# Order of the gathered rows and the returned intermediate rows in the expert slots of a fused attention and mixture-of-experts kernel

## The diff under test

In loop slots the high and the low part of the gathered rows of slot k+2 are taken before those of the first half of the returned h of slot k+1. In an expert's last slot TensorE turns h's first half first, makes two of the four steps of the second half's down products, and only then turns the gathered rows; ScalarE and VectorE follow that order, with the split of the gathered rows one weight piece later.

```diff
                 first_down(k, e, par)
                 if e + 1 < E:
+                    turn_h(e + 3, 0)
+                    pe.wait_ge(hl_done, 2 * k + 2)
+                    down(par, range(ET // 2, ET // 2 + 2))
                     turn_rows(k + 2)
-                    turn_h(e + 3, 0)
-                second_down(k, par)
-                if e + 1 < E:
+                    down(par, range(ET // 2 + 2, ET))
                     turn_h(e + 3, 1)
+                else:
+                    second_down(k, par)
...
                 read_h(k + 1, 1)
+                hi_of_x(k + 2)
                 hi_of_moved(k + 1, 0)
-                hi_of_x(k + 2)
                 hi_of_moved(k + 1, 1)
...
-                split_next(3, 5)
+                split_next(3, 6)
+                hi_of_h(e + 3, 0)
+                split_next(6, 7)
                 hi_of_x(k + 2)
-                split_next(5, 6)
-                hi_of_h(e + 3, 0)
-                split_next(6, 8)
+                split_next(7, 8)
                 hi_of_h(e + 3, 1)
...
                 turn_blocks(k + 1, 1)
+                lo_of_x(k + 2)
                 lo_of_moved(k + 1, 0)
-                lo_of_x(k + 2)
                 finish(k)
...
                 split_next(0, 6)
+                lo_of_h(k + 1, 0)
+                split_next(6, 7)
                 lo_of_x(k + 2)
-                split_next(6, 7)
-                lo_of_h(k + 1, 0)
                 split_next(7, 8)
                 finish(k)
```

## The computation

```
x = dense(attention(q, k, v))            # 4608 rows of 512
out = x.copy()
rows with x @ w_skip > 0: e = argmax(x @ w_gate), p = softmax weight of e
    h = relu(x_row @ w1[e])              # 512 -> 1024
    out_row = x_row + p * (h @ w2[e])    # 1024 -> 512
```

## Baseline

| | |
|---|---|
| time, median of 3 | 1337.75 us (1336.61 to 1339.53) |
| profiled execution: own time, span | 1342.62 us, 1340.9 us |
| granted TensorE clock, mean | 0.994 |
| TensorE busy | 1295.5 us, 97% |
| VectorE, ScalarE, GpSimd busy | 949.1, 778.4, 365.1 us |
| DMA h_turned<-wide on the chain that ended last | 9% |

### Profiler output for the unedited kernel

One profiled execution on the slowest core, in us unless ns is written; L12 is line 12 of the kernel. 1 busy time (PEld: TensorE's weight loads), 2 busy tenths in 40 slices (PEclk: granted clock), 3 DMA queues, 4 the chain that ended last, 5 costly groups with the idle time before them and its releaser, 6 DMA issues.

```text
span 1340.9 us, 20842 instructions
## 1 busy us (share of the span) xinstructions
PE 1295.5 (97%) x6778; PEld 1137.5 (85%) x6778; DVE 949.1 (71%) x2345; ACT 778.4 (58%) x1735; POOL 365.1 (27%) x330
## 2 busy tenths in 40 slices
PE   9999999999999999999999999999988889999997
PEld 8998999999998989999999989898776767777776
DVE  5767979797887979797987979776576563443543
ACT  4676758576776758586776758556475441121321
POOL 6223334232323334242323324102211111111111
PEclk9999999999999999999999999999999999999999
DMA  7431313131311313131311312137377544334322
GB/s 280 163 132 57 110 41 107 40 115 35 118 48 52 111 36 111 40 107 44 105 57 55 111 37 95 50 128 230 112 223 255 201 132 128 122 117 135 115 94 97
DMA packets 88459, 145.65 MB, mean 109 GB/s; under 512 B 13128, under 2 KB 42056, under 8 KB 88240
## 3 DMA queue, kind: packets, MB, share of 16 engines
q1 hardware_dynamic: 44496, 88.98, 20.0%
q10 hardware_dynamic: 37760, 41.95, 9.7%
q0 software_dynamic: 6112, 13.56, 3.2%
HBM read 109.63 MB, written 37.56 MB: 110 GB/s over the span
## 4 chain that ended last, share of the span: by engine, by line
PE 78%; DMA 9%; DVE 5%; ACT 3%; issue 2%; ACTq 1%; POOL 0%; DVEq 0%; POOLq 0%
PE h_ps L792 30%; PE y_ps L807 29%; DMA h_turned<-wide 9%; PE h_ps L904 7%; PE pair_ps L773 3%; PE y_ps L918 2%; PE pair_ps L755 2%; DVE wide L1496 1%; DVE rows_t_lo L1483 1%; PE t_ps L762 1%; ACTq L1180 1%; ACT weights_hi L1034 1%; ACT rows_t_hi L1186 1%; DVE rows_t_lo L1503 1%; DVE weights_lo L1356 1%
## 5 line engine op out<-in xcount | busy, mean ns | idle before, releaser
L792 PE MATMUL h_ps<-rows_t_hi,weights_lo 128*128 128x384 f32 (+1 forms) x772 | 261.0, 338 | 0.2 <-DVE rows_t_lo L1316 0.2
L792 PE MATMUL h_ps<-rows_t_hi,weights_hi 128*128 128x384 f32 (+1 forms) x772 | 260.2, 337 | 0.0
L792 PE MATMUL h_ps<-rows_t_lo,weights_hi 128*128 128x384 f32 (+1 forms) x772 | 258.9, 335 | 0.0
L1383 DVE SCALAR_TENSOR_TENSOR products<-scratch,wide 128x512 f32<-128x512 f32 x297 | 238.9, 804 | 7.4
L807 PE MATMUL y_ps<-weights_hi,g_lo 128*128 128x512 f32 x576 | 228.5, 397 | 1.2 <-DVE g_lo L1362 1.0
L807 PE MATMUL y_ps<-weights_lo,g_hi 128*128 128x512 f32 x576 | 226.5, 393 | 0.0
L807 PE MATMUL y_ps<-weights_hi,g_hi 128*128 128x512 f32 x576 | 225.7, 392 | 0.0
L1109 ACT ACTIVATE scratch<-h_ps 128x384 f32<-128x384 f32 x192 | 94.6, 493 | 221.1 <-PE h_ps L792 219.6
L1362 DVE TENSOR_TENSOR g_lo<-scratch,g_hi 128x384 fp32r<-128x384 f32 x192 | 123.8, 645 | 82.3 <-ACT g_hi L1034 79.2
L792 PEld LDWEIGHTS h_ps<-rows_t_hi,weights_lo 128*128 128x128 f32 x772 | 145.1, 188 | 12.2 <-DVE rows_t_lo L1316 4.4
L792 PEld LDWEIGHTS h_ps<-rows_t_lo,weights_hi 128*128 128x128 f32 x772 | 145.0, 188 | 7.2
(11 more groups left out here) (195 smaller groups left out, 2614.7 us busy)
## 6 DMA issues: line engine op xcount, KB each, us to landing
qk_raw<-in_qk SPq DMA_DIRECT2D x60, 512.0 KB, 3.5
expert_raw<-in_w ACTq DMA_DIRECT2D x30, 512.0 KB, 5.4
expert_raw<-in_w SPq DMA_DIRECT2D x22, 512.0 KB, 5.7
h_turned<-wide ACTq DMA_DIRECT2D x40, 256.0 KB, 3.0
wide<-h_turned ACTq DMA_DIRECT2D x40, 256.0 KB, 2.8
out<-scratch SPq DMA_DIRECT2D x12, 768.0 KB, 3.7
x_rows<-scratch SPq DMA_DIRECT2D x12, 768.0 KB, 5.7
v_raw<-in_v SPq DMA_DIRECT2D x66, 128.0 KB, 2.0
```

What stands on the lines that cost most here:

```text
L792: mm = pe.matmul(h_ps[f % 2][:, begin:end], w[:, f // PAIR, kt, fs], x[:, z, kt, begin:end], start=kt == 0 and n == 0, stop=kt == KT - 1 a ...
L1383: dve.scalar_tensor_tensor(products[:, :], x2_sb[:, t, :], 1.0, gate_w[:, e, :], ALU.mult, ALU.mult, accum_out=logits[:, t, e:e + 1]).then ...
```

## On the chip

Run time went down by 0.91%.

The kernel after takes 1326.05 us (median of 4 runs, 1323.71 to 1328.21), against 1338.23 us for the kernel before in the same comparison: ratio 0.9909, 95% interval 0.9889 to 0.993, so 9.4 to 14.9 us faster. The profiled execution took 1326.5 us, with a span of 1324.7 us; TensorE is busy for 1292.6 us of it (98%), VectorE 949.6 us, ScalarE 777.2 us, GpSimd 365.4 us. The mean granted TensorE clock over it is 0.999 (0.994 in the profiled execution before).

A forecast was written before the change was run, and what follows sets the result against it. The prediction took TensorE as the bound of the expert part but for short stalls; 14 us from 20 loop slots and 1 to 2 us net from last slots gave 1322.5 us, between 1317 and 1331 us.

The forecast's parts named there:

- The main cause: Loop slots: up products wait for the gathered rows' low part behind four operations on returned h; turned, it starts 0.81 us earlier.
- The gain feeds itself: Loop slots: block transposes starting h's trip wait for the up products, and the returning trip releases the next slot's split.
- The bound by VectorE's queue: Loop slots: VectorE idle only 0.71 us before the block transpose, so each slot can shrink by about 0.7 us.
- The term that was too large: Loop slots: about 0.7 us less per slot in steady state, 14 us for 20 slots.
- The last slots: Experts' last slots: two opposing effects, counted as 1 to 2 us net gain.
- a covered wait for the gather: Last slots: later turn of gathered rows covers part of 13.3 us of waits, 1 us for each of three.
- a later low part of the gathered rows: Last slots: it stands behind one more weight split and h's low part, about 1.5 us later in some, mostly absorbed.
- The way to the other side: h's trip still paces loop slots, no gain; six last slots lose 1.5 us each: 1347 us; slower by over 0.2%: 0.03.

## Review

### Why the prediction was right, and which term it sized wrongly

The prediction was 1322.5 us within 1317 to 1331, faster by some 15 us: 14 us from the 20 loop slots and 1 to 2 us from the experts' last slots. Measured were 1326.05 us, 12.2 us faster.

*The main cause: right, and shown.* The prediction said that in the loop slots the up products wait for the low part of the gathered rows, which stood on VectorE behind four operations on the returned h that nothing needs so early, and that turning this order gives most of the gain. With the loop order alone changed the kernel took 1328.75 us against 1339.37 us, a ratio of 0.9918 (0.9899 to 0.9938); with the whole change the ratio was 0.9909 (0.9889 to 0.993). Over twelve loop slots in a row a slot went from 12.60 to 12.10 us in both. In the profiled executions TensorE's idle time in the expert part fell from 36.5 to 25.2 us with the loop order alone, and to 23.8 us with the whole change.

*The gain feeds itself: right, but for one link.* A stall that TensorE could have made up elsewhere would be worth nothing. Here the up products start h's trip through memory, the end of that trip releases ScalarE's split, and that split released the next up products; the chain of work that ended last shows this circle slot after slot in the kernel before. Up products that start earlier shorten the period. The prediction said that the returning trip releases the split; in the trace it is not the rows' return but the landing of h's second write, which ScalarE awaits before it issues the last read (174.4 us of ScalarE's idle time in the 20 loop slots before).

*The bound by VectorE's queue: right.* The subtraction that makes the low part of the gathered rows was to start 0.81 us earlier, but VectorE was idle for only 0.71 us ahead of the block transpose of h, so the prediction allowed 0.7 us. In the trace after, that transpose has no idle time ahead of it, and the stretch from ScalarE's split to it is 0.70 us shorter (4.77 against 5.47 us). The chain now runs through VectorE instead of the up products.

*The term that was too large: 0.7 us per loop slot, 14 us in all.* It took the trip of h as constant. Measured, a slot of the twelve gained 0.49 us. The rest went into the trip: from issue to landing the second write of h took 3.58 us on average instead of 3.17, while the first fell from 2.28 to 2.03 us. With only a quarter of the rows gathered the second write took 3.16 us on the chain, and the slot 11.78 us: the write shares the transfer engines with the gather of the next rows, and in the new order the gather starts 2.4 us ahead of that write in place of 3.3, and its packets run on for 0.5 to 0.9 us behind the write's start. The Trainium skill, in DMA: Bandwidth & Descriptors, section "Issuing engines are not separate DMA queues", says that transfers started by ScalarE, SyncE or GpSimd run on the same 16 engines and interleave. The trace agrees: the write is issued by ScalarE, the gather by GpSimd, and the size of the one set the time of the other.

*The last slots: the size came out, but not by the way foretold, so by luck.* The prediction set a covered wait for the gather against a later low part of the gathered rows and kept 1 to 2 us. With the last slots alone changed the kernel took 1336.87 us against 1339.37 us, ratio 0.9984 (0.9969 to 1.0). Both effects are there: in the stretch with six of them, up to about 1100 us, the waits for the gather fell from 13.3 to 2.6 us, and the stalls of the up products rose from 6.2 to 16.7 us. They cancel (19.5 and 19.3 us). Over the whole expert part of the profiled executions TensorE was idle 0.6 us less and busy 4.6 us less for the same matmuls: nearly all that these executions gained is clock, which the prediction had in no term. Why the waits cancel is not shown; it would fit that they are set by the work of VectorE and ScalarE and by the gather, not by TensorE's own order. Taking the gathered rows one weight piece earlier in the last slots of the kernel after moved the same waits back in part (14.6 us became 15.5) and gave 1324.53 us, no difference that these runs can tell.

*What the sum lacked.* From the kernel before to the one after, the profiled expert part is 17.1 us shorter: 12.7 us of idle time, 11.3 of which the loop order gives by itself, where the prediction had 15 to 16 in all, and 4.4 us of busy time that came with the clock and stood in no term. As far as the clock gave a part of the 12.2 us between the medians too, the measured time lies nearer to the forecast than the prediction's terms earned.

*The way to the other side did not happen.* The prediction's strongest way to a slower kernel was that h's trip goes on pacing the slots, so that the loop gains nothing. The trip is still on the chain, but the change shortened what stands between two trips.

What stays open: how much of the 12.2 us between the medians is clock. The mean granted clock was 0.994 to 0.997 in 13 later runs of the kernel before, 0.996 to 0.997 in 4 with the loop order alone, 0.995 to 0.999 in 10 with the last slots alone and 0.998 to 1.0 in 4 of the kernel after. So in every comparison some of the gain goes along with the clock, but the split into idle and busy time comes from one profiled execution of each kernel.

### What to carry to other kernels

Where several engines take their work in program order, look at what stands ahead of the operation that a stalled engine waits for, and ask of each piece when its own result is needed; a swap that moves no work gave 0.8% here. Size the gain by the idle time that is left on the next link of the circle, not by the stall, and allow for transfers that then come closer to each other. And read a stall row by stretch before judging a change by it: here its total fell by 1.1 us while the kernel gained 12, since one place lost its stalls and another took over a wait that had stood under a different name. Last, take an engine's idle time and its busy time apart before crediting a small gain to a wait: that of the last slots was nearly all busy time.

### What the runs showed beyond that

TensorE's granted clock fell to 0.50, the lower of its two levels, 1.2 GHz, in four places of the expert part of the kernel before, in two with the loop order alone, in one with the last slots alone, in one of the kernel after, and in none of the kernel after with the gathered rows one weight piece earlier. Each time it fell during or just behind an idle time of TensorE of 2.0 to 3.3 us, spent waiting for a gather or for the low part of the gathered rows. The kernel before in one of the last slots, windows (length, busy us and count per engine, then the clock, DMA share and GB/s):

```profile
1016.00:1021.40 5.40, 2.45 (x12) 1.72 (x10) 4.35 (x4) 5.18 (x6) 1.64 (x1) 0.95 0.66 201
1021.40:1024.00 2.60, 2.60 (x11) 2.41 (x12) 1.23 (x2) 1.47 (x3) 0.00 (x0) 0.50 0.74 165
1024.00:1026.50 2.50, 2.50 (x12) 2.00 (x11) 2.39 (x3) 2.47 (x4) 0.00 (x0) 0.96 0.80 309
```

Behind an idle time of 2.95 us the clock is 0.50, and the four transposes that come next span 1.11 us in place of 0.60. From there to the second `turn_h` of the slot TensorE needed 5.07 us (1021.38 to 1026.45); the same work in the slot before, behind a wait of 3.09 us, had taken 3.70 us (1005.68 to 1009.38), so such a wait doesn't always cost this. What it costs in up products is seen in two loop slots of the kernel before, the 24 of the first behind an idle time of 2.06 us:

```profile
1101.38:1108.71 7.33, 7.33 (x25) 5.93 (x26) 2.85 (x10) 1.26 (x2) 2.04 (x2) 0.77 0.32 107
1115.58:1121.31 5.73, 5.73 (x25) 4.77 (x26) 2.85 (x10) 1.26 (x2) 2.05 (x2) 1.00 0.32 97
```

The Trainium skill, in TensorE: Matmul & The Clock Gate, section "Part 1: The HAM clock gate", describes a gate that passes half of the array's clock pulses in its throttled state; the 0.50 agrees with that. The kernel with the last slots alone changed has as many idle times of 1.9 us or more in its expert part as the kernel before, five, but one of them was followed by the lower clock, and four before; the runs don't tell why.
